# First three rounds of the second layer in another order, two working rows laid into X, and the last down step ahead of the first pair's products

## The diff under test

TensorE makes `down(NS - 1)` before the seven up products of the first pair. On ScalarE and VectorE, the steps of the first three pairs are written in another order: `keep_acc` of the last block comes earlier, `keep_q1(0)` and `keep_q5(0)` come before `xc_second(1)`, `xc_first(2)` comes earlier, the softmax steps `soft(2, 0)` and `soft(3, 1)` stand together, and the third pair is written out. In the loop, which now begins at the fourth pair, `keep_y` stands behind `keep_q1` and `keep_q5`. The working rows e3[1] and lnv[0] lie in the columns of X of tokens 0 to 511, whose pairs have been split by then, so that they are 4 x 256 views; `sb("g_gap", ...)` keeps the place of the others. The operations and their sizes are as before.

```diff
--- before.py
+++ after.py
@@ -97,7 +97,7 @@
         ra.close()
         stage = [sb(f"stage{n}", [P, UNIT]) for n in range(2)]
         gn = sb("gn", [P, 1])
-        lnv1 = sb("lnv1", [P, F2])
+        lnv1 = sb("lnv1", [P, KC, 2 * P])
         rstd = sb("rstd", [P, 4])
         rms_eps = sb("rms_eps", [P, 1])
         ln_eps = sb("ln_eps", [P, 1])
@@ -152,8 +152,10 @@
         for q in W2_ORDER:
             w2_lo[q] = sb(f"w2_lo{q}", [P, 2, HF], F32R, ra)
         h2[1] = sb("h2_1", [P, F2], F32, ra)
-        e3 = [sb(f"e3_{n}", [P, F2], F32, ra) for n in range(2)]
-        lnv = [sb("lnv0", [P, F2], F32, ra), lnv1]
+
+        e3 = [sb("e3_0", [P, KC, 2 * P], F32, ra), X[:, :, 0:2 * P]]
+        sb("g_gap", [P, 2 * F2], F32, ra)
+        lnv = [X[:, :, 2 * P:4 * P], lnv1]
         xc_hi = [sb("xc_hi0", [P, 7, 2, P], F32R, ra), xc_hi1]
         xc_lo = [sb("xc_lo0", [P, 7, 2, P], F32R, ra), xc_lo1]
         v2 = sb("v2", [P, HF], F32, ra)
@@ -463,7 +465,7 @@
                     pe.wait_ge(lt_lo_done, t)
                 for c in range(NC2):
                     last = nc.tensor.transpose(t_ps[:, c // 4, (c % 4) * P:(c % 4 + 1) * P],
-                                               lnv[n][:, c * P:(c + 1) * P], ident[:, :])
+                                               lnv[n][:, c // 2, c % 2 * P:(c % 2 + 1) * P], ident[:, :])
                 last.then_inc(t_done, 1)
 
             def down2(t, n, first, chunks=range(NC2)):
@@ -481,9 +483,9 @@
                 if chunks[-1] == NC2 - 1:
                     last.then_inc(y_done, 1)
 
+            down(NS - 1)
             for q in range(7):
                 up2(0, q)
-            down(NS - 1)
             for i in range(1, NP2):
                 t = 2 * i - 2
                 up2(i, Q1)
@@ -649,10 +651,10 @@
                 if t == 0:
                     act.wait_ge(glo_done, NS)
                 elif t == 1:
-                    act.wait_ge(acc_done, NS)
+                    act.wait_ge(xcv_done, 8)
                 else:
                     act.wait_ge(solu_done, t - 1)
-                nc.scalar.activation(e3[n][:, :], h2[n][:, :], ACT.Exp, bias=tiny[:, n, 0:1],
+                nc.scalar.activation(e3[n][:, :, :], h2[n].rearrange("p (a b) -> p a b", a=KC), ACT.Exp, bias=tiny[:, n, 0:1],
                                      accum_out=tiny[:, n, 1:2]).then_inc(e3_done, 1)
 
             def lt_part(t, n, first=False):
@@ -666,11 +668,13 @@
 
             def centre(t, n):
                 act.wait_ge(mu_done, t + 1)
-                nc.scalar.activation(lnv[n][:, :], lnv[n][:, :], ACT.Identity, bias=tiny[:, n, 5:6]).then_inc(ln_done, 1)
+                nc.scalar.activation(lnv[n][:, :, :], lnv[n][:, :, :], ACT.Identity, bias=tiny[:, n, 5:6]).then_inc(ln_done, 1)
 
             def variance(t, n):
                 act.wait_ge(ln_done, t + 1)
-                nc.scalar.activation(e3[n][:, :], lnv[n][:, :], ACT.Square, accum_out=tiny[:, n, 6:7]).then_inc(var_done, 1)
+                if t >= 2:
+                    act.wait_ge(final_rstd, t - 1)
+                nc.scalar.activation(e3[n][:, :, :], lnv[n][:, :, :], ACT.Square, accum_out=tiny[:, n, 6:7]).then_inc(var_done, 1)
                 act.wait_ge(var_done, t + 1)
                 nc.scalar.activation(tiny[:, n, 7:8], tiny[:, n, 6:7], ACT.Ln, bias=ln_eps[:, :], scale=1.0 / F2
                                      ).then_inc(lnvar_done, 1)
@@ -747,40 +751,55 @@
             nc.scalar.preload_act_table_set("natural_log_exp_and_others")
             xc_first(1)
             w2_part(0)
-            xc_second(1)
+            keep_acc(NB - 1)
             keep_q1(0)
             keep_q5(0)
+            xc_second(1)
             w2_part(1)
             keep_v(0)
+            w2_part(2)
             soft(0, 0)
-            w2_part(2)
-            keep_acc(NB - 1)
             soft(1, 1)
             centre(0, 0)
+            centre(1, 1)
             keep_q1(1)
-            centre(1, 1)
             keep_q5(1)
             lt_part(0, 0, True)
             w2_part(3)
+            xc_first(2)
             lt_part(1, 1, True)
             keep_v(1)
             variance(0, 0)
             variance(1, 1)
-            xc_first(2)
             soft(2, 0)
+            soft(3, 1)
             xc_second(2)
-            soft(3, 1)
             centre(2, 0)
             centre(3, 1)
-            keep_y(0, 0, True)
             variance(2, 0)
             variance(3, 1)
+            keep_y(0, 0, True)
+            keep_q1(2)
+            keep_q5(2)
+            lt_part(2, 0)
             xc_first(3)
-            for i in range(2, NP2):
+            lt_part(3, 1)
+            keep_v(2)
+            keep_y(1, 1, True)
+            soft(4, 0)
+            soft(5, 1)
+            xc_second(3)
+            centre(4, 0)
+            centre(5, 1)
+            keep_y(2, 0)
+            variance(4, 0)
+            variance(5, 1)
+            xc_first(4)
+            for i in range(3, NP2):
                 t = 2 * i
-                keep_y(t - 3, 1, i == 2)
                 keep_q1(i)
                 keep_q5(i)
+                keep_y(t - 3, 1)
                 lt_part(t - 2, 0)
                 if i < NP2 - 1:
                     xc_second(i + 1)
@@ -970,7 +989,8 @@
                 if t >= 2:
                     dve.wait_ge(t_done, t - 1)
                     dve.wait_ge(var_done, t - 1)
-                vec.scalar_tensor_tensor(out=lnv[n][:, :], in0=h2[n][:, :], scalar=st[:, 3:4], in1=e3[n][:, :],
+                vec.scalar_tensor_tensor(out=lnv[n][:, :, :], in0=h2[n].rearrange("p (a b) -> p a b", a=KC),
+                                         scalar=st[:, 3:4], in1=e3[n][:, :, :],
                                          op0=ALU.mult, op1=ALU.mult, accum_out=st[:, 4:5]).then_inc(solu_done, 1)
                 dve.wait_ge(solu_done, t + 1)
                 vec.tensor_scalar(st[:, 5:6], st[:, 4:5], -1.0 / F2, None, ALU.mult).then_inc(mu_done, 1)
@@ -1058,28 +1078,38 @@
             g_part(NS - 1)
             xc_first(1)
             w2_part(0)
+            keep_acc(NB - 1)
+            take_c11(0)
             xc_second(1)
-            take_c11(0)
             w2_part(1)
             take_rest(0)
-            keep_acc(NB - 1)
             do_solu(0, 0)
             do_solu(1, 1)
             w2_part(2)
+            lt_part(0, 0)
             take_c11(1)
-            lt_part(0, 0)
             w2_part(3)
             lt_part(1, 1)
             take_rest(1)
+            xc_first(2)
+            xc_second(2)
             finish_rstd(0, 0)
             finish_rstd(1, 1)
-            xc_first(2)
-            xc_second(2)
             do_solu(2, 0)
             do_solu(3, 1)
             finish_rstd(2, 0)
             finish_rstd(3, 1)
-            for i in range(2, NP2):
+            lt_part(2, 0)
+            take_c11(2)
+            xc_first(3)
+            lt_part(3, 1)
+            take_rest(2)
+            xc_second(3)
+            do_solu(4, 0)
+            do_solu(5, 1)
+            finish_rstd(4, 0)
+            finish_rstd(5, 1)
+            for i in range(3, NP2):
                 t = 2 * i
                 if i < NP2 - 1:
                     xc_first(i + 1)
```

## What the kernel has to compute

```python
h = x @ w_in                      # 2304x512 @ 512x1024
e = np.exp(h - np.max(h, axis=-1, keepdims=True))
sm = e / (np.sum(e, axis=-1, keepdims=True) + 1e-09)
solu = h * sm
mu = np.mean(solu, axis=-1, keepdims=True)
var = np.mean((solu - mu) ** 2, axis=-1, keepdims=True)
ln = (solu - mu) / np.sqrt(var + 1e-06) * g_ln
return (ln @ w_out).astype(np.float32)
```

## The kernel as it stood

| | before |
|---|---|
| time, median of 3 | 663.55 us |
| time of the profiled execution | 663.17 us |
| its span | 661.4 us |
| TensorE matmuls busy (PE) | 644.8 us, 97% of the span |
| VectorE busy (DVE) | 274.5 us, 41% |
| ScalarE busy (ACT) | 291.0 us, 44% |
| granted TensorE clock, mean | 0.997 |
| chain that ended last | PE 92%, DVE 4%, ACT 2%, issue 1%, DMA 1% |

### Its profile

One profiled execution on the slowest core, in us unless ns is written; L12 is line 12 of the kernel. 1 busy time (PEld: TensorE's weight loads), 2 busy tenths in 40 slices (PEclk: granted clock), 3 DMA queues, 4 the chain that ended last, 5 costly groups with the idle time before them and its releaser, 6 DMA issues.

```text
span 661.4 us, 8703 instructions
## 1 busy us (share of the span) xinstructions
PE 644.8 (97%) x3426; PEld 542.4 (82%) x3426; DVE 274.5 (41%) x620; ACT 291.0 (44%) x513; POOL 1.4 (0%) x9
## 2 busy tenths in 40 slices
PE   6999999999999999999999999999889999999998
PEld 5887888888888899888888888887668888888886
DVE  0896333241111311411113214547866765675461
ACT  2687444322222222222222223446776567656652
POOL 0000000000000000000000000000000000000000
PEclk9999999999999999999999999999999999999999
DMA  9952333200000000000000112001000000000001
GB/s 343 421 228 82 109 96 96 63 1 0 1 0 1 1 1 1 2 0 1 0 1 1 32 33 63 1 0 65 0 33 17 17 33 32 17 17 32 33 17 48
DMA packets 9912, 32.08 MB, mean 49 GB/s; under 512 B 1296, under 2 KB 1424, under 8 KB 9360
## 3 DMA queue, kind: packets, MB, share of 16 engines
q1 hardware_dynamic: 9872, 31.53, 13.2%
HBM read 26.81 MB, written 4.72 MB: 48 GB/s over the span
## 4 chain that ended last, share of the span: by engine, by line
PE 92%; DVE 4%; ACT 2%; issue 1%; DMA 1%; DVEq 0%; ACTq 0%
PE bank L309 24%; PE bank L310 24%; PE bank L311 24%; PE bank L451 4%; PE bank L453 4%; PE bank L452 4%; PE bank L326 2%; PE bank L340 2%; PE bank L465 2%; PE bank L350 1%; DMA kvt<-kv_pairs 1%; DVE lnv L973 1%; DVE xs_lo L815 0%; ACT e L673 0%; ACT ot L685 0%
## 5 line engine op out<-in xcount | busy, mean ns | idle before, releaser
L868 DVE TENSOR_TENSOR g_lo<-gb,g_hi 128x512 fp32r<-128x512 f32 (+1 forms) x80 | 51.1, 638 | 263.5 <-ACT g_hi L547 263.5
L540 ACT ACTIVATE gb<-bank 128x512 f32<-128x512 f32 (+1 forms) x80 | 44.4, 555 | 263.4 <-PE bank L311 263.4
L309 PE MATMUL bank<-xs_hi,win_hi 128*128 128x512 f32 (+1 forms) x320 | 118.5, 370 | 0.2
L309 PE MATMUL bank<-g_hi,wout_hi 128*128 128x512 f32 (+1 forms) x320 | 117.8, 368 | 0.0
L311 PE MATMUL bank<-xs_hi,win_lo 128*128 128x512 f32 (+1 forms) x320 | 117.8, 368 | 0.0
L310 PE MATMUL bank<-xs_lo,win_hi 128*128 128x512 f32 (+1 forms) x320 | 117.8, 368 | 0.0
L310 PE MATMUL bank<-g_lo,wout_hi 128*128 128x512 f32 (+1 forms) x320 | 117.7, 368 | 0.0
L311 PE MATMUL bank<-g_hi,wout_lo 128*128 128x512 f32 (+1 forms) x320 | 117.7, 368 | 0.0
L309 PEld LDWEIGHTS bank<-xs_hi,win_hi 128*128 128x128 f32 x320 | 60.4, 189 | 11.6 <-DVE xs_lo L815 1.5
L309 PEld LDWEIGHTS bank<-g_hi,wout_hi 128*128 128x128 f32 x320 | 60.3, 188 | 10.3 <-issue 0.3
L311 PEld LDWEIGHTS bank<-xs_hi,win_lo 128*128 128x128 f32 x320 | 60.3, 189 | 10.1
(11 more groups left out here) (94 smaller groups left out, 713.9 us busy)
## 6 DMA issues: line engine op xcount, KB each, us to landing
stage<-w_out SPq DMA_DIRECT2D x12, 512.0 KB, 3.5
kvt<-kv_pairs SPq DMA_DIRECT2D x8, 640.0 KB, 11.0
qs<-qt SPq DMA_DIRECT2D x4, 1152.0 KB, 9.4
out<-ot SPq DMA_DIRECT2D x18, 256.0 KB, 2.0
kvt<-kv_pairs SPq DMA_DIRECT2D x8, 512.0 KB, 11.7
stage<-w_in SPq DMA_DIRECT2D x8, 512.0 KB, 3.4
w2raw<-w_in SPq DMA_DIRECT2D x4, 512.0 KB, 3.6
ident<-ident_in SPq DMA_DIRECT2D x1, 64.0 KB, 8.4
```

Source lines behind the costliest of these rows:

```text
L309: nc.tensor.matmul(dst, w_hi, x_hi, start=start, stop=False)
L540: nc.scalar.activation(gb[s % 2][:, 0:n], h_ps[s % 4][:, 0:n], ACT.Mish).then_inc(g_done, 1)
L868: vec.tensor_tensor(g_lo[s % 2][:, 0:n], gb[s % 2][:, 0:n], g_hi[s % 2][:, 0:n], ALU.subtract).then_inc(glo_done, 1)
```

## Expected

TensorE was taken to bound the kernel, waiting for nothing from the fourth pair on. Terms 1.5 + 0.2 + 0.6 + 1.75 - 0.5 were given as 3.5 us, 3.2 after strided rows: 660.3 us, range 658.0 to 662.2.

## Measured

Change in run time: -0.41%.

The changed kernel took 661.06 us (median of 5 runs, 660.53 to 661.84) against 663.62 us before (5 runs): a ratio of 0.9959, 95% interval 0.9945 to 0.9973. The prediction was 660.3 us. The profiled execution took 660.83 us.

What follows compares the result with a forecast made beforehand.

Steps and rivals of the forecast that it cites:

- this wait: First pair, TensorE at Q3 waiting for `keep_q5`: 1.5 us expected to go, with `keep_q5` put first.
- the 1.6 us wait at the first transposes: First `turn`, behind softmax, product and centring of tile 0: expected to stay at 1.6 us.
- the 0.8 us wait at the second: Before the second `turn`: expected to stay or shrink to 0.6 us; the sum counts 0.2 us for it.
- The wait at the third pair: TensorE's 2.1 us at Q3 of the third pair: expected gain 0.4 to 0.8 us, 0.6 in the sum.
- The wait of half a us forecast for the next transposes: At the `turn` after Q3 of the third pair: a new wait might appear, 0.5 us taken off the sum.
- The clock term: Ten us stretch at mean granted clock of 0.81 and 0.84: full level most likely kept, winning 1.75 us.
- The failed step: From the fourth pair on TensorE waits for nothing, so only losses between first layer's end and third pair can be won.
- its 0.1 us net for the third pair: Third pair: 0.6 us won at Q3, less 0.5 us for a possible wait at the next `turn`.
- The way to a slower kernel: First `turn` wait passes 2 us, clock falls there, later wait stays: 665.8 us; slower given 0.06.
- The little that the prediction took off for their strided access: Strided working rows: a little taken off the gain, from 3.5 to 3.2 us.

## Afterwards

### Why the prediction was right on the time, and which of its steps were not

The forecast, 660.3 us with a range of 658.0 to 662.2, held the measured 661.06 us. Its sum of 3.2 us (the terms as written add up to 3.55, less a little) was put together from terms of which several were off.

**The main cause of the gain: ScalarE's order at the first pair.** In the kernel before, TensorE stood idle for 1.55 us ahead of a product of the first pair, because ScalarE's two copies `keep_q1(0)` and `keep_q5(0)`, the second of which frees this product, stood behind `xc_second(1)`, which itself waited 1.4 us for its input. The kernel before with only those two copies put first took 662.18 us, against 663.97 us beside it (ratio 0.9970), while the whole change reached 0.9959. By the trace the swap brings the first transposes 1.85 us forward, 0.3 us more than the wait: the product behind the wait started 1.94 us after the one ahead of it, and the next one 0.34 us later, where 0.23 us is the spacing without a wait. The prediction expected this wait to go and took 1.5 us for it; the mechanism was right and the size a little small. It left open how much the moved down step had to do with it.

**The down step ahead of the first pair is worth next to nothing here.** With it alone the kernel took 663.71 us (ratio 1.0003), and the changed kernel with it put back, and with it the copies of `keep_acc`, took 661.45 us, 0.12 us later at the first transposes. Alone it does remove the first wait, but it pulls 1.28 us of VectorE's copies into the chain ahead of the first softmax product, which leaves 0.77 us; and the clock fell in nine of ten runs instead of half of them, in five to a mean of 0.994 or 0.995, where the kernel before never showed less than 0.997. At an equal mean clock it is 0.7 to 1.0 us faster than the kernel before (663.4 against 664.1 us at 0.997). Why its clock falls more often is open. In the whole change those copies stand earlier.

**The early gain is not taken up later.** The prediction said that the 1.6 us wait at the first transposes would stay and the 0.8 us wait at the second stay or shrink to 0.6. They measured 1.50 us and 0.24 us, the latter with a new wait of 0.28 us at the product before it. So the wait did shrink, but the 0.2 us counted for it came to 0.03 us: the lead was 1.97 us at the first transposes and 2.00 us at the second.

**The wait at the third pair was mis-sized.** TensorE's longest wait, 2.07 us, was ahead of a product of the third pair that ScalarE's `keep_q5(2)` frees. The prediction took only 0.4 to 0.8 us off it, since it held that VectorE's `finish_rstd` now comes into the chain ahead of the products, against 1.6 us of ScalarE's work (`xc_first(3)` and a `keep_y`) moved behind `keep_q5(2)`. But the kernel before had it in that chain too, from 476.25 to 477.29 us in its trace, ahead of `xc_first(2)`. Measured, the wait is 0.70 us, 1.4 us less. The wait of half a us forecast for the next transposes was 0.24 us.

**The clock term was much too large.** The prediction took 1.75 us, the stretch of ten us times the missing share of the clock, and took it as lost in each run. The missing share is read rightly: the granted clock was 1.00 until the long wait ended at 493.1 us, and 0.50 from there to 496.5 us, with TensorE at work throughout. But it is not what was lost. The six products behind the wait took 2.68 us there and 1.65 us in a run at full clock of the kernel with only the two copies put first, and that run then waited 0.69 us for the input of the next transposes; of 1.03 us this leaves 0.34 us. Behind the start of those transposes the fallen clock cost another 0.36 us, so 0.70 us by the trace. What makes up the last 0.36 of the 1.75 us is open. Of 26 runs of the kernel before, thirteen had a mean clock of 0.997 and took 664.13 us on average, the others, at 0.999 or 1.0, 663.51 us: 0.62 us, in half of the runs.

**The failed step: that TensorE waits for nothing from the fourth pair on.** This was read from the trace of before and carried over to the change, which writes out the third pair. There ScalarE's `xc_second(3)` had moved behind `soft(5, 1)`, so that VectorE, whose part of that step stands ahead of its softmax product of tile 4, started that product 1.9 us late, and TensorE waited 1.26 us at the transposes of tile 5. The lead over the kernel before fell from 4.55 to 2.79 us there. With that one step put ahead of the softmax again the kernel took 659.53 us (ratio 0.9936), and TensorE did not wait there. The prediction had no term for it.

**The pieces, and the luck.** The profiled executions before and after lie 2.79 us apart at the transposes of tile 5, counted from the second layer's first product. Of that, 2.00 us came early, 0.70 us is the clock, and 0.09 us is left for the rest of the third pair's order: it won 1.85 us up to the next transposes and handed 1.76 us back in the fourth pair's round. The forecast came within 0.8 us in part by luck. It had the clock 1.05 us too high and the early gain 0.3 us too low, and its 0.1 us net for the third pair (0.6 won, 0.5 lost) met the measured 0.09 us only because two misses of 1.25 us cancelled, one on what was won and one on what was given back.

With the third pair's order put back, the runs at full clock took 661.08 us on average, as long as the changed kernel, and the runs with a fallen clock 662.35 us. What the third pair's new order gives beyond 0.09 us is that the clock no longer falls: the 18 runs of the four kernels that have it (the changed one, and those with the down step back, the rows back, or `xc_second(3)` early) all had a mean clock of 0.999 or 1.0, where thirteen of 26 runs of the kernel before had 0.997. The wait of 0.7 us in place of 2.1 us is the likely reason; no wait between the two was tried.

**The way to a slower kernel did not come.** The prediction's slower case needed the wait at the first transposes to pass 2 us and the clock to fall there. The wait there was 1.50 us, and the granted clock stayed at 1.00 in all windows from 440 to 520 us. Even with the last down step moved alone, where this wait was 2.70 us, the clock of the profiled run was 1.00 behind it.

**The working rows in X** cost and gave nothing: in buffers of their own the kernel took 660.89 us. The little that the prediction took off for their strided access was not there.

### What to carry to other kernels

When steps of an in-order engine are put in another order, follow each step's consumers on the other engines as well. Here a step placed late on ScalarE held up VectorE's whole list, as VectorE had its part of it ahead of critical work, and the wait came out on TensorE some 15 us later. A change made of many moves is best taken apart: one swap gave most of the gain, one move gave next to nothing, and one took back 1.5 us.

An engine's idle time just ahead of a step that waits is the place to put short work that others wait for. From what a fallen clock costs, take off the waits that a full clock would bring instead (0.69 of 1.03 us here), and look at several runs before calling it a cost of each.

### What the runs showed of the hardware

The granted clock fell behind a wait of about 2.1 us in some executions of a kernel and not in others, with the same waits. It was still 1.00 during the wait and fell when TensorE was at work again: at the end of the wait, at 493 us, in the kernel before, and 1.5 us behind it with the down step alone. Counted by a mean clock of 0.997 or less, it fell in thirteen of 26 runs of the kernel before, in four of seven with the third pair's order put back, in three of six of the kernel before with only `keep_q1(0)` and `keep_q5(0)` put ahead of `xc_second(1)`, and in nine of ten with the down step alone, whose wait at the first transposes is 2.7 us. It fell in none of the 18 runs with a wait of 0.7 us in that place. Where it fell is seen only in the one profiled run of each kernel. In the first three kernels the runs with a fall took 0.6, 1.3 and 1.0 us longer on average; the traces show 0.7 us in the first two. The page "TensorE: Matmul & The Clock Gate" of the Trainium skill, section "What's actually happening", says that the count of matmuls made at the low clock at the start of a kernel varies between its runs. These runs show the like for falls in the middle of a kernel, with mean clocks from 0.994 to 1.0 in the ten runs of the down step alone.

In a fallen stretch the products started 0.43 us apart instead of 0.23 us, which is the 1.2 GHz level:

```profile
498.25 0.63 PE L451 MATMUL bank<-w_hi,xc_hi 128*128 128x512 f32 x1
...
499.54 0.63 PE L451 MATMUL bank<-w_hi,xc_hi 128*128 128x512 f32 x1
```

These two, of the kernel with the down step alone, are three products apart, 1.29 us, so 0.43 us each. The same page, section "Wait — 56ns, not 53.3ns?", gives 426.7 ns from start to start for 512 columns at 1.2 GHz, and this trace agrees with 430 ns; at 2.4 GHz it gives 215.7 ns, where the traces here have 0.227 us (2.72 us for twelve), and for this kernel the measured spacing is the one to use.
